# A half's third store and third load of expert weights issued ahead of the load of the second token products

### What is the reference?

```python
def _attn_ref(r, k, v, w, u):
    for t in range(S):
        kt, vt, rt, wt = (k[:, :, t], v[:, :, t], r[:, :, t], w[:, :, t])
        cur = np.einsum('bhd,bhe->bhde', u[None] * kt, vt)
        y[:, :, t] = np.einsum('bhd,bhde->bhe', rt, state + cur)
        state = wt[:, :, :, None] * state + np.einsum('bhd,bhe->bhde', kt, vt)

def _moe_ref(x, w_in, w_out, alpha):
    h = x @ w_in
    g = np.maximum(h, 0.0) + alpha * np.minimum(h, 0.0)
    return g @ w_out

def _moe2_ref(x, w_gate, w1, w2):
    logits = x @ w_gate
    expert_idx = np.argmax(logits, axis=1)
    ...
    for e in range(E):
        mask = expert_idx == e
        h = np.maximum(x[mask] @ w1[e], 0.0)
        out[mask] = gate_w[mask, None] * (h @ w2[e])
```

### Which lines change?

In `middle`, the load of the second token products moves from ahead of the third store and the load behind it (`store_hu(j + 1)`, `load_hu(j + 3)`) to behind the two. `load_v(b, half, 1)` stays where it was and so now stands first. Nothing else changes; the waits within each helper are the same.

```diff
                 store_hu(j)
                 load_hu(j + 2)
                 if b < B:
-                    load_tok(b, half, 1)
                     load_v(b, half, 1)
                 store_hu(j + 1)
                 load_hu(j + 3)
+                if b < B:
+                    load_tok(b, half, 1)
                 store_hu(j + 2)
                 load_hu(j + 4)
```

### Where does the old version spend its time?

One profiled execution on the slowest core, in us unless ns is written; L12 is line 12 of the kernel. 1 busy time (PEld: TensorE's weight loads), 2 busy tenths in 40 slices (PEclk: granted clock), 3 DMA queues, 4 the chain that ended last, 5 costly groups with the idle time before them and its releaser, 6 DMA issues.

```text
span 771.5 us, 17776 instructions
## 1 busy us (share of the span) xinstructions
PE 731.8 (95%) x6779; PEld 514.2 (67%) x6779; DVE 470.6 (61%) x970; ACT 365.3 (47%) x735; POOL 393.3 (51%) x379
## 2 busy tenths in 40 slices
PE   5899999999998999999999999998999999999996
PEld 3476655656655666665666666556788878878874
DVE  8898858778667777777787764645333323323321
ACT  3654566666656656647757665553122212212210
POOL 7454497778768759768777876252101111111111
PEclk9989999999999999999999999999999999999998
DMA  9928455465374663654644247994699776776773
GB/s 342 393 90 231 166 190 194 138 229 187 102 257 188 212 218 121 235 179 161 221 141 173 84 163 243 342 358 156 227 391 401 281 256 209 242 264 210 241 259 120
DMA packets 42695, 170.05 MB, mean 220 GB/s; under 512 B 5198, under 2 KB 13136, under 8 KB 37104
## 3 DMA queue, kind: packets, MB, share of 16 engines
q1 hardware_dynamic: 30160, 108.18, 39.5%
q10 hardware_dynamic: 8928, 50.51, 18.5%
q0 software_dynamic: 3520, 10.17, 3.4%
HBM read 132.30 MB, written 37.33 MB: 220 GB/s over the span
## 4 chain that ended last, share of the span: by engine, by line
PE 63%; POOL 9%; DMA 8%; DVE 6%; issue 6%; ACT 3%; SPq 1%; POOLq 0%; ACTq 0%; DVEq 0%
PE bank L1752 5%; PE bank L1754 5%; PE bank L1753 5%; PE bank L1743 5%; PE bank L1740 5%; PE bank L1741 5%; PE bank L1895 5%; PE bank L1897 5%; PE bank L1896 5%; PE bank L1861 4%; PE bank L1862 4%; PE bank L1863 4%; DMA arena<-w_exp_dram 3%; POOL act_buf L613 3%; DMA route_rows<-xrow,pos 2%
## 5 line engine op out<-in xcount | busy, mean ns | idle before, releaser
L613 POOL TENSOR_TENSOR act_buf<-act_buf 128x384 f16<-128x384 f32 x128 | 120.4, 940 | 138.9 <-ACT act_buf L809 137.8
L1306 DVE SCALAR_TENSOR_TENSOR act_buf<-neg,slope,bank 128x384 f32<-128x384 f32 x128 | 77.7, 607 | 91.6 <-ACT neg L802 90.9
L699 POOL DMA_INDIRECT out_dram<-neg,dest x28 | 27.6, 985 | 202.0 <-DVE neg L1569 202.0
L1752 PE MATMUL bank<-arena,act_buf 128*128 128x392 f16 x384 | 127.1, 331 | 2.4 <-ACT xrow L765 2.2
L1754 PE MATMUL bank<-arena,act_buf 128*128 128x392 f16 x384 | 126.9, 331 | 0.0
L1753 PE MATMUL bank<-arena,act_buf 128*128 128x392 f16 x384 | 126.9, 330 | 0.0
L1740 PE MATMUL bank<-xh,arena 128*128 128x384 f16 x384 | 125.1, 326 | 1.4 <-DVE arena L1038 0.8
L1741 PE MATMUL bank<-xl,arena 128*128 128x384 f16 x384 | 124.9, 326 | 0.0
L1861 PE MATMUL bank<-shared,arena 128*128 128x128 f16 x672 | 114.1, 219 | 2.2 <-DVE shared L1495 1.7
L1862 PE MATMUL bank<-shared,arena 128*128 128x128 f16 x672 | 114.1, 219 | 0.0
L1863 PE MATMUL bank<-shared,arena 128*128 128x128 f16 x672 | 114.1, 219 | 0.0
(11 more groups left out here) (187 smaller groups left out, 1555.3 us busy)
## 6 DMA issues: line engine op xcount, KB each, us to landing
arena<-expert_split ACTq DMA_DIRECT2D x28, 1536.0 KB, 7.7
arena<-w_exp_dram SPq DMA_DIRECT2D x32, 768.0 KB, 6.3
expert_split<-arena SPq DMA_DIRECT2D x32, 768.0 KB, 4.4
arena<-expert_split SPq DMA_DIRECT2D x9, 1536.0 KB, 9.3
arena<-rk_in_dram SPq DMA_DIRECT2D x24, 512.0 KB, 6.4
arena<-rk_tok_dram SPq DMA_DIRECT2D x24, 384.0 KB, 3.7
arena<-w_dram SPq DMA_DIRECT2D x24, 256.0 KB, 6.4
shared<-route_rows ACTq DMA_DIRECT2D x31, 197.0 KB, 2.5
```

What stands on the lines that cost most here:

```text
L613: pool.tensor_tensor(gl[:, f % 4, :], gf[:, f % 4, :], gh[:, f % 4, :], ALU.subtract).then_inc(gl_done, 1)
L1752: pe.matmul(at, gh[:, f % 4, ts], woh[:, f, :], start=(f == 0), stop=False)
```

### How fast was the old version?

| what | value |
|---|---|
| time, median of 3 runs | 772.44 us (772.15 to 773.25) |
| the profiled execution's own time | 773.2 us |
| its span | 771.5 us |
| TensorE matmul busy | 731.8 us (95%) |
| VectorE busy | 470.6 us (61%) |
| GpSimd busy | 393.3 us (51%) |
| ScalarE busy | 365.3 us (47%) |
| DMA | 170.05 MB, mean 220 GB/s |
| granted TensorE clock, mean | 0.988 of full speed |

### Faster or slower?

Run time went down by 0.96%.

| what | before | after |
|---|---|---|
| time, median | 772.67 us (772.15 to 773.25, 4 runs) | 766.74 us (765.41 to 767.01, 4 runs) |
| ratio | | 0.9904, 95% interval 0.9884 to 0.9924 |
| the profiled execution's own time | 773.2 us | 766.91 us |
| its span | 771.5 us | 765.2 us |
| TensorE matmul busy | 731.8 us | 731.0 us |

The kernel became faster by about 6 to 7 us, just under 1%. The new kernel's lines have numbers higher by one behind the moved call, so L855 of before is L856 here, and L802 is L803. First SyncE's own issues in one half, those that answer to the earlier trace rows: start us, the issue's own us, queue, line, what.

What follows compares the result with a forecast made beforehand. TensorE was taken as the bound, except for 7.4 us of idleness in five stretches; less 2.0 us for VectorE that gave a 5.4 us gain, 772.4 - 5.4 = 767.0 us, range 764.3 to 770.2.

Steps and rivals of the forecast that it cites:

- The path: Near 284 us: row_sums frees SyncE, expert load lands 8.77 us after issue, ScalarE scales after 4.63 us idle, TensorE's transposes follow.
- The collision: Third store and load, leaving some 5.6 us earlier, no longer collide with the fourth pair, which left 2.65 us behind them.
- five short stretches: Near the end of each half TensorE idles 1.15, 1.86, 1.76, 1.26 and 1.34 us, together 7.4 us, the most winnable.
- That deduction: VectorE, busy 7.48 of 8 us there, makes ktok_l late by itself: 0.4 us per half, 2.0 us taken off.
- The way in which it might not have won: VectorE, not ScalarE, paces that stretch and the earlier burst slows a neighbouring load: about 772.5 us; chance of same time 0.08.

### Why was the prediction right?

The forecast was 767.0 us, 5.4 us less than before, and the kernel took 766.74 us, 5.9 us less by the medians.

**The main cause.** In each of five halves ScalarE waited 4.0 to 5.5 us for the half's third load of expert weights to land, while its next activations for the dense layer stood behind that wait; VectorE's work for TensorE stood behind those, and TensorE waited 4.4 us in all for it (`ytok`, L1172), which fell to nothing. With SyncE's order left alone and only ScalarE's two conversions of that load moved to later steps, the stretch of the trace that holds the five waits fell from 308.7 to 301.8 us; the change itself brings it to 301.5 us. The load was late because SyncE, held by the token load's wait, let go of the token load, the load of v, the store of 768 KB and the load within 1.4 us. With the store and v put ahead of the token load and its wait, and the expert load still behind, the stretch took 301.6 us: the crowd had to go, and a start of the load ahead of the wait was not needed.

**The path was read rightly.** The forecast followed the chain of waits from the reduction on VectorE through SyncE's issue, the landing 8.77 us later and ScalarE's conversion to TensorE. It expected store and load to leave some 5.6 us earlier and ScalarE to find the data there. Against the token load, the load moved from 1.40 us behind to 4.16 us ahead, 5.56 us, and ScalarE's 26.4 us of waits fell to 3.2 us. What is left is one wait at about 111 us, in the first half, which the change does not touch.

**The collision was only half named.** The forecast put the crowding down to the fourth store and load, which followed 2.65 us behind the third store and load. With the third store and v moved ahead of the token load, the fourth store still followed the third load by 3.23 us (2.21 us before), and the load landed in 4.7 us with no loss. So it was enough to take away what stood in front, released by the same wait: over the same stretch, moving v alone from in front of the load won 3.4 us, moving the token load behind won 3.9 us, and moving the store and v won 7.1 of the 7.2 us. These shares do not add up, because the first 3.34 us of each wait cost nothing.

On "DMA: Bandwidth & Descriptors", section "Queues, rings and completion order", the Trainium skill says that each DMA engine takes the descriptors of one ring in their order, though a later one may finish its write before an earlier one. By that rule a load waits for the bytes issued ahead of it by the same sequencer, and the direction agrees: 8.77 us with 1,344 KB (384 + 192 + 768) released ahead of it, 4.7 us with 384 KB. It does not fit byte by byte: with the 384 KB of token products moved behind it the load took 8.28 us (274.90 to 283.18), and with the 192 KB of v gone from in front 7.75 us (274.64 to 282.39).

The bytes ahead are not all that counted. Before the change the DMA engines moved 3.25 MB between the issue of the token load (274.28 us) and the landing of the expert load (284.45 us), nearly all of it in SyncE's queue, and only 2.16 MB of that are the load and what stood ahead of it. So about 1.1 MB issued behind the load moved before it had landed. After the change it was 1.69 MB from the third store's issue to the landing, of which 1.57 MB are the pair itself. The fourth store and load may thus have had a part in the 8.77 us, as the forecast had it; no run moved them alone, so their share stays open.

**The size was close in part by luck.** The forecast took TensorE's idle time in five short stretches, 7.4 us, as the most that could be won, and took off 2.0 us for a wait that VectorE causes by itself (for `ktok_l`). That deduction was nearly right: the wait for `ktok_l` is 2.1 us before and after, and 0.9 us of another wait for VectorE stay too, so idle time there fell by 4.4 us (7.37 to 2.95 us) where the forecast had 5.4 us. What it left out lies elsewhere. Counted from mark to mark of an instruction that comes once in each half, the kernel won 7.20 us: 4.4 us of these waits for `ytok`; 1.6 us of idle time outside the five stretches, most of it in one half, where a GpSimd held up by ScalarE had sent the third scatter of rows late and TensorE's wait behind it fell from 1.6 to 0.4 us; and 1.22 us less busy time of TensorE for the same 2447 matmuls. Why the same matmuls were busy for less was not tested; the profiler models the ends of matmuls. So the term that was too small is the gain, 5.4 us forecast against 7.2 us measured on that stretch. The rest of the profiled execution was 0.9 us longer after the change than before, and it ranged from 461.6 to 464.7 us over all seven kernels, without a relation to the edits that the runs show. This is why the whole time shows 5.9 us by the medians and 7.4 us by the ratio (0.0096 of 772.67), and why a hit within 0.3 us says little.

**The way in which it might not have won did not occur.** That was VectorE pacing the stretch behind ScalarE. VectorE's instructions were untouched in the run with ScalarE's conversions moved, and that run won 6.9 us. VectorE's busy time fell all the same, from 231.3 to 223.0 us both there and after the change, nearly all of it in one operation (L1074, 23.0 to 14.1 us for 15 of them). Its long ones, 2.4 to 3.3 us against 1.0 us, start 17 to 18 us behind the end of ScalarE's wait; what lengthens them was not tested.

### What carries over to other kernels?

An engine that issues transfers in one fixed order holds up everything behind its first unmet wait, and when that wait ends it lets go of all of it at once; so sort such a list by when each item's release comes, and look at what stands in front of the transfer that a compute engine needs next. Compare an engine's wait with the room that its consumer has: here the first 3.34 us of each wait were free, so moves that cut the mean wait by only 0.9 us took away about half of the loss, and shortening a wait that is already under that room is worth nothing. To prove that a wait is the cause, move the work that waits and leave the transfer alone.

### What did the runs show of the hardware that was not expected?

A load of 768 KB took 8.77 us to land when a token load, a load of v and a 768 KB store had been issued up to 1.4 us ahead of it, 5.7 us when only the store had, 0.45 us ahead, and 4.7 us when only the token load had, 0.38 us ahead. In the first case about 1.1 MB issued behind it on the same queue moved before it had landed. How much a partner costs did not follow its size: 192 KB less in front took 1.0 us off the landing time in one half (8.77 to 7.75 us), and 384 KB moved from in front to behind took 0.5 us off (8.28 us). In another half the landing time did not fall with v gone: it was 8.5 us against 8.2 us before. Why, no run here shows.
